# Scoring half tiles with two groups of experts side by side, and moving the scaling and the squares

## What was changed

- In a half tile the output is now written to all 128 partitions of layer 0's row buffer: ACT copies the two halves of the bank crosswise into `tmp_b`, each scaled by the gate's weight, and one DVE instruction scales the bank and adds. Both halves of the partitions then hold the same 64 rows. In layer 1 ACT makes one scaled copy, and the DVE instruction covers 64 partitions.
- A second table, `emb_two`, holds experts 0 to 3 in the lower half of the partitions and 4 to 7 in the upper. ACT loads it once all tokens are scattered, into the buffer they came from. A half tile is scored with four products against this table. The weight and the negated scores of the upper half are made in the places where they are used.
- The squares of slot i are now made by ACT in slot i+1, after the relu and, in the loops, after the copy of the next x. Layer 1's first slot makes those of the last slot of layer 0.
- In layer 1's second slot the copy of the next x stands ahead of the gate's exponentials.
- The bounds of layer 0 (`tables`) are computed inside both branches of the fast/general choice, ahead of the jump out of it.
- At the layer change the rank matmuls stand after the third chunk of the second product, not after the second.

```diff
--- before.py
+++ after.py
@@ -153,6 +153,8 @@
         dot_out = [x[:, at:at + DM] for x in spare for at in range(0, x.shape[1], DM)]
         assert len(dot_out) == E
         tau_c = sb("tau_c", [P, 2])
+        emb_two = x_tok[:, :, :].rearrange("p j c -> p (j c)")[:, 0:E // 2 * DM]
+        s_emb_two = sem("s_emb_two")
 
 
         w1_sb = sb("w1_sb", [P, 2 * KC * FF])
@@ -200,6 +202,8 @@
         s_pool0 = sem("s_pool0")
         s_const = sem("s_const")
         s_iota = sem("s_iota")
+        s_tab_fast = sem("s_tab_fast")
+        s_tab_gen = sem("s_tab_gen")
         s_general = sem("s_general")
         s_small = sem("s_small")
         s_gw = sem("s_gw")
@@ -991,6 +995,14 @@
 
                 act.dma_start(emb, expert_emb.rearrange("e d -> (e d)").partition_broadcast(P)).then_inc(s_emb_ld, 16)
 
+            def load_emb_halves():
+
+                act.wait_ge(x_binned, 1)
+                for at, es in ((0, slice(0, E // 2)), (UNIT, slice(E // 2, E))):
+                    act.dma_start(emb_two[at:at + UNIT, :],
+                                  expert_emb[es, :].rearrange("e d -> (e d)").partition_broadcast(UNIT))\
+                        .then_inc(s_emb_two, 16)
+
             def first_copy():
 
                 act.wait_ge(x_tile[0], EARLY * TILE_DMAS)
@@ -1074,15 +1086,19 @@
                         act.wait_ge(L.d, i + (1 + FIRST))
                         nc.scalar.activation(d8_out[:, :], d8[:, :], ACT.Exp, accum_out=e_sum[:, :]).then_inc(L.ex, 1)
 
-                def high_sums(i):
-
+                def other_sums(i):
+
+                    act.wait_ge(L.sc, i + (1 + FIRST))
                     act.wait_ge(L.mm2, i + (1 + FIRST))
                     act.wait_ge(L.y, i + FIRST)
-                    nc.scalar.activation(tmp_b[0:UNIT, :], banks[4][UNIT:P, :], ACT.Copy).then_inc(L.yt, 1)
-
-                def squares(i):
-                    act.wait_ge(L.y, i + (1 + FIRST))
-                    act.wait_ge(L.row, i + FIRST)
+                    if n == 0:
+                        nc.scalar.activation(tmp_b[UNIT:P, :], banks[4][0:UNIT, :], ACT.Copy, scale=scale[0:UNIT, :])
+                    nc.scalar.activation(tmp_b[0:UNIT, :], banks[4][UNIT:P, :], ACT.Copy,
+                                         scale=scale[UNIT:P, :]).then_inc(L.yt, 1)
+
+                def squares_before(L, i):
+                    act.wait_ge(L.y, i + FIRST)
+                    act.wait_ge(L.row, i + (FIRST - 1))
                     nc.scalar.activation(y_sq, y_sb, ACT.Square, accum_out=y_norm[:, :]).then_inc(L.sq, 1)
 
                 if n == 0:
@@ -1095,22 +1111,25 @@
                     act.sem_inc(L.yt, 1)
                     emb_squares(range(2, E))
                     nc.scalar.activation(emb_root, emb_ss, ACT.Sqrt).then_inc(s_emb_rt, 1)
+                    load_emb_halves()
                     fills(range(0, 1))
-                    squares(0)
                 else:
                     act.sem_inc(L.xt, 1)
                     relu_full(0)
+                    squares_before(layers[0], end)
                     act.wait_ge(x_tile[1], EARLY * TILE_DMAS)
                     x_copy(L, 1)
                     act.sem_inc(L.yt, 1)
                     fills(range(0, 1))
                     gate_exps(0, 0)
                 relu_full(1)
-                gate_exps(1, 1)
+                if n == 0:
+                    gate_exps(1, 1)
+                    squares_before(L, 1)
                 next_copy(2)
+                if n == 1:
+                    gate_exps(1, 1)
                 act.sem_inc(L.yt, 1)
-                if n == 0:
-                    squares(1)
                 fills(range(1, E // 2))
                 if n == 1:
                     next_weights(layers[0], E - 1 + BUFS, end)
@@ -1119,16 +1138,16 @@
                         relu_full(i)
                         gate_exps(i, e)
                         next_copy(i + 1)
+                        if n == 0:
+                            squares_before(L, i)
                         act.sem_inc(L.yt, 1)
-                        if n == 0:
-                            squares(i)
                     with act.Fori(mid, end) as i:
                         relu_half(i)
                         gate_exps(i, e)
                         next_copy(i + 1)
-                        high_sums(i)
                         if n == 0:
-                            squares(i)
+                            squares_before(L, i)
+                        other_sums(i)
                     if n == 0 and e < E - 1 or n == 1 and e < E - BUFS:
                         next_weights(L, n * E + e + BUFS, end)
 
@@ -1308,7 +1327,7 @@
                 dve.wait_ge(L.xt, i + FIRST)
                 squares_turned(x_g).then_inc(L.t1, 1)
 
-            def tables(n, L):
+            def tables(n, L, link):
 
                 dve.wait_ge(L.counts, 1)
                 total, fill_to = banks[7][:, 0:E], tab_f[:, FILL_ROW, :]
@@ -1355,7 +1374,7 @@
 
             def experts(n, L, slots0):
                 dve.wait_ge(L.table, 1)
-                STEP_LINKS = 13 if n == 0 else 19
+                STEP_LINKS = 14 if n == 0 else 19
                 at, no = 0, 0
 
                 def here(i):
@@ -1371,7 +1390,7 @@
                     issue(ins)
                     dve.wait_ge(L.link, STEP_LINKS * at + no)
 
-                def gate_weights(i, e, row):
+                def gate_weights(i, e, row, half):
 
                     if n == 1:
                         mine = pay[:, bass.ds(row, 1), :].rearrange("p o c -> p (o c)")
@@ -1402,7 +1421,11 @@
                         chain(V.tensor_scalar(g_tmp4[:, 1:2], e_sum[:, :], 1e-9, None, ALU.add))
                         chain(V.scalar_tensor_tensor(out=g_tmp4[:, 2:3], in0=e_sig[:, :], scalar=1.0,
                                                      in1=g_tmp4[:, 1:2], op0=ALU.add, op1=ALU.mult))
-                    V.reciprocal(scale[:, :], g_tmp4[:, 2:3]).then_inc(L.sc, 1)
+                    if half:
+                        issue(V.reciprocal(scale[UNIT:P, :], g_tmp4[0:UNIT, 2:3]))
+                        V.reciprocal(scale[0:UNIT, :], g_tmp4[0:UNIT, 2:3]).then_inc(L.sc, 1)
+                    else:
+                        V.reciprocal(scale[:, :], g_tmp4[:, 2:3]).then_inc(L.sc, 1)
                     dve.wait_ge(L.sc, i + (1 + FIRST))
                     if n == 1:
                         ids = mine[:, E + 1:E + 2]
@@ -1427,8 +1450,9 @@
                     dve.wait_ge(L.mm2, i + (1 + FIRST))
                     dve.wait_ge(L.yt, i + 1)
                     y_free(i)
-                    chain(V.tensor_tensor(y_sb[0:UNIT, :], banks[4][0:UNIT, :], tmp_b[0:UNIT, :], ALU.add))
-                    V.tensor_scalar(y_sb[0:UNIT, :], y_sb[0:UNIT, :], scale[0:UNIT, :], None, ALU.mult).then_inc(L.y, 1)
+                    rows = P if n == 0 else UNIT
+                    V.scalar_tensor_tensor(out=y_sb[0:rows, :], in0=banks[4][0:rows, :], scalar=scale[0:rows, :],
+                                           in1=tmp_b[0:rows, :], op0=ALU.mult, op1=ALU.add).then_inc(L.y, 1)
 
                 def y_rows(i):
 
@@ -1439,20 +1463,28 @@
                     chain(V.tensor_reduce(r1[:, 0:1], cmp1[:, :], AX.X, ALU.add))
                     V.tensor_tensor(sidx[:, :], r1[:, 0:1], r1[:, 1:2], ALU.add).then_inc(L.pos, 1)
 
-                def next_scores(i):
+                def next_scores(i, half):
 
                     dve.wait_ge(L.y, i + (1 + FIRST))
                     V.memset(pad_v[:, 0:1], 0.0)
                     ids = pay[:, bass.ds(i + 1, 1), 2 * E:2 * E + 1].rearrange("p o c -> p (o c)")
                     issue(V.tensor_scalar(r1[:, 4:5], ids, 0.0, None, ALU.is_gt))
                     issue(V.tensor_tensor(pre1[:, :], pre1[:, :], hot1[:, :], ALU.add))
-                    for e in range(E):
-                        t_ = V.tensor_tensor_reduce(dot_out[e], y_sb, emb[:, e * DM:(e + 1) * DM], 1.0, 0.0,
+                    if half:
+                        dve.wait_ge(s_emb_two, 32)
+                    table, scored_here = (emb_two, E // 2) if half else (emb, E)
+                    for e in range(scored_here):
+                        t_ = V.tensor_tensor_reduce(dot_out[e], y_sb, table[:, e * DM:(e + 1) * DM], 1.0, 0.0,
                                                     ALU.mult, ALU.add, dot[:, e:e + 1])
                     chain(t_)
                     dve.wait_ge(L.yc, i + (1 + FIRST))
                     neg = y_row[:, DM:DM + E]
-                    chain(V.tensor_tensor(neg, dot[:, :], emb_inv, ALU.mult))
+                    few = E // 2
+                    if half:
+                        issue(V.tensor_tensor(neg[0:UNIT, 0:few], dot[0:UNIT, 0:few], emb_inv[0:UNIT, 0:few], ALU.mult))
+                        chain(V.tensor_tensor(neg[0:UNIT, few:E], dot[UNIT:P, 0:few], emb_inv[UNIT:P, few:E], ALU.mult))
+                    else:
+                        chain(V.tensor_tensor(neg, dot[:, :], emb_inv, ALU.mult))
```

(12 more changed lines are left out.)

## The computation

```python
# first mixture: x is the attention's output, one row of 512 per token
logits = x @ w_gate
e_idx = np.argmax(logits, axis=1)
gate_w = softmax(logits)[np.arange(N), e_idx]
eom = 1.0 / (1.0 + np.exp(-(x @ w_output_gate)))
for e in range(E):
    mask = e_idx == e
    h = np.maximum(x[mask] @ w1[e], 0.0)
    out[mask] = gate_w[mask, None] * eom[mask, e, None] * (h @ w2[e])
# second mixture: x is the first one's output
xn = x / (np.linalg.norm(x, axis=-1, keepdims=True) + 1e-06)
en = expert_emb / (np.linalg.norm(expert_emb, axis=-1, keepdims=True) + 1e-06)
logits = xn @ en.T / tau
expert_idx = np.argmax(logits, axis=1)
# then as above, with gate_w alone
```

## Baseline

| what | value |
|---|---|
| time, median of 3 runs | 1032.52 us (1030.95 to 1033.49) |
| profiled execution, its own time | 1030.28 us |
| its span in the trace | 1028.4 us |
| granted TensorE clock, share of full | 0.993 |
| PE busy | 983.0 us (96%) |
| DVE busy | 663.7 us (65%) |
| ACT busy | 341.3 us (33%) |
| POOL busy | 190.0 us (18%) |

### Profiler output for the unedited kernel

The page is one execution under the profiler, slowest core; times in us unless marked ns, Lnnn a source line. Parts: engine busy times, 40 slices in busy tenths (PEclk is TensorE's granted clock), DMA queues, the critical chain, the costliest instruction groups (busy, mean ns, idle before and its releaser), DMA issues.

```text
span 1028.4 us, 25270 instructions
## 1 busy us (share of the span) xinstructions
PE 983.0 (96%) x6666; PEld 688.8 (67%) x6666; DVE 663.7 (65%) x2707; ACT 341.3 (33%) x1087; POOL 190.0 (18%) x406
## 2 busy tenths in 40 slices
PE   4999999999999999999999998999999999999993
PEld 3788888877656757675767675665757665676771
DVE  6788888866887877688677768544454435435332
ACT  3877777744232222222222222012121212112111
POOL 1122222421122111122111132201110111111011
PEclk9999999999999999999999999999999999999997
DMA  9976658765133515151515150456524345211100
GB/s 175 228 177 149 154 144 229 276 246 148 43 112 118 188 43 189 42 187 44 190 40 195 42 201 23 88 194 209 186 82 160 95 137 189 55 32 40 37 20 14
DMA packets 148576, 131.65 MB, mean 128 GB/s; under 512 B 96204, under 2 KB 121100, under 8 KB 146320
## 3 DMA queue, kind: packets, MB, share of 16 engines
q1 hardware_dynamic: 123136, 51.42, 21.8%
q10 hardware_dynamic: 17376, 57.75, 15.3%
q0 software_dynamic: 7984, 21.56, 6.0%
HBM read 102.52 MB, written 26.92 MB: 126 GB/s over the span
## 4 chain that ended last, share of the span: by engine, by line
PE 50%; issue 24%; DMA 12%; POOL 5%; DVE 4%; POOLq 1%; ACT 1%; SPq 0%; ACTq 0%; DVEq 0%
PE bank L1634 13%; PE bank L1644 13%; DMA bins<-q_in,sidx 11%; PE bank L1528 7%; PE bank L1580 5%; PE bank L1619 4%; PE bank L1756 4%; PE bank L1732 3%; POOL q_in L878 3%; POOL pad_p L821 2%; PE bank L1546 1%; DMA bins<-x_tok,sc_i 1%; DMA gates_w<-n_moe_w_output_gate_dram 1%; PE bank L1740 0%; POOL x_g L657 0%
## 5 line engine op out<-in xcount | busy, mean ns | idle before, releaser
L1634 PEld LDWEIGHTS bank<-x_gt,w_sb 128*128 128x128 f32 x1856 | 210.3, 192 | 8.3 <-issue 8.2
L1634 PE MATMUL bank<-x_gt,w_sb 128*128 128x128 f32 x1856 | 214.3, 277 | 0.1
L1644 PE MATMUL bank<-w_sb,h_t 128*128 128x512 f32 x464 | 204.2, 593 | 0.1
L821 POOL TENSOR_TENSOR pad_p<-zeros 128x1 f32<-128x1 f32 x159 | 34.8, 219 | 764.5 <-DVE y_two L1424 229.6
L1644 PEld LDWEIGHTS bank<-w_sb,h_t 128*128 128x128 f32 x464 | 86.2, 191 | 97.1 <-issue 96.6
L1049 ACT ACTIVATE h_t<-bank 128x256 f32<-128x256 f32 x168 | 61.5, 383 | 248.2 <-PE bank L1634 238.2
L1288 DVE STREAM_TRANSPOSE x_st<-x_g 128x512 f32<-128x512 f32 x66 | 73.1, 1108 | 53.1 <-DMA pay<-bins 42.4
L1634 PEld LDWEIGHTS bank<-x_gt,kv 128*128 128x128 f32 x832 | 94.2, 192 | 5.2 <-issue 3.5
L1634 PE MATMUL bank<-x_gt,kv 128*128 128x128 f32 x832 | 95.9, 276 | 0.8 <-ACT x_gt L987 0.8
L1644 PE MATMUL bank<-kv,h_t 128*128 128x512 f32 x208 | 93.4, 602 | 0.0
L1086 ACT ACTIVATE y_two<-y_two 128x512 f32<-128x512 f32 x32 | 20.2, 631 | 189.6 <-DVE y_two L1424 149.7
(11 more groups left out here) (206 smaller groups left out, 1359.5 us busy)
## 6 DMA issues: line engine op xcount, KB each, us to landing
w_sb<-in_moe_w_dram ACTq DMA_DIRECT2D x18, 2048.0 KB, 11.3
kv<-in_moe_w_dram ACTq DMA_DIRECT2D x8, 2048.0 KB, 8.5
x_g<-bins SPq DMA_DIRECT2D x388, 32.0 KB
w_sb<-in_moe_w_dram SPq DMA_DIRECT2D x4, 2048.0 KB, 15.4
q_in<-in_q_dram SPq DMA_DIRECT2D x24, 256.0 KB, 3.8
kv<-in_k_dram SPq DMA_DIRECT2D x24, 256.0 KB, 4.5
kv<-in_v_dram SPq DMA_DIRECT2D x24, 256.0 KB, 3.4
kv<-in_moe_w_dram SPq DMA_DIRECT2D x2, 2048.0 KB, 13.4
```

Source lines behind the costliest of these rows:

```text
L821: return nc.gpsimd.tensor_tensor(pad_p[:, at:at + 1], zeros[:, 0:1], zeros[:, 0:1], ALU.add)
L1634: m_ = T.matmul(banks[k][:, f * P:(f + 1) * P], w1[:, c * FF + at:c * FF + at + P], x_gt[:, c, :], start=(c == 0), stop=(c == KC - 1))
L1644: m_ = T.matmul(banks[4][:, :], h_t[:, c, :], w2[:, c * DM:(c + 1) * DM], start=(c == 0), stop=(c == FC - 1))
```

## Expected

TensorE, busy for 96% of the span, was taken as the bound, so only its gaps could be won: 5.5 + 1.0 + 0.8 + 0.5 = 7.8 us, lowered to 7.3, giving 1025.2 us, between 1022.5 and 1029.0.

## On the chip

Run time stayed within half a per cent, up by 0.22%.

The changed kernel takes 1034.49 us (median of 22 runs, 1031.81 to 1037.35), the kernel before 1032.11 us (22 runs, 1030.11 to 1035.27). The ratio is 1.0022, 95% interval 1.0014 to 1.003: slower by 2.4 us, where 7.3 us less were forecast.

The account below looks back on a forecast made before the run.

Parts of the forecast that it names:

- work in slack: Extra vector operations, second activation copy of about 0.6 us and second table's load were said to fall into slack, unpriced.
- the way to a slower end: Start of layer 0: ScalarE waits to load the table until tokens are scattered; first fill, tile 2 late; 1037 us; chance 0.04.
- Its other half: In the slower end, VectorE, bound to the next slot's squares, delays every half tile by about 1 us.
- the tables moved ahead of the jump: Start of layer 0: the tables start one earlier, but TensorE waits for nothing there; counted as zero.
- Half tiles that follow half tiles: Layer 0: three pairs each lose 1.84 us of waits for one-hot rows and relu; 5.5 us, all counted.
- The layer change: Between the layers: the rank's 1.00 us wait for the last half tile's scores goes, through half scoring and later place.
- The wait for x in the same slot: Layer 1's second slot: x's copy ahead of the gate exponentials removes TensorE's 0.8 us wait for x.
- The end: Very end of the kernel: the scaling pass of 0.48 us disappears from the output chain; counted as 0.5 us.

## Looking back

### Why the prediction was wrong

The forecast was 7.3 us less, 1025.2 us; measured were 2.4 us more, 1034.49 us against 1032.11. Of the 9.3 us between forecast and measurement 6.35 us are one misplaced load; the other 2.9 us are spread over the rest of the change, most of them over the half tiles and the layer change, whose gains came out smaller.

**The main cause: the load of the second table was counted as work in slack.** It stood in ScalarE's program ahead of the first fill of a bin, waited for the last scatter of tokens, and then put 1 MB of reads in front of that fill. SyncE loads tile 2 of layer 0 only when the fill has landed, and tile 2 had no slack at all in the kernel before: its x was copied by 248.7 us of the span, and TensorE began it at 248.73. With the load, TensorE waited 5.34 us there and ran the next product in 9.10 us instead of 7.41. The kernel before with this load alone took 1038.99 us, 7.0 us more. The changed kernel with the load moved behind the fill took 1028.14 us, 6.35 us less, and faster than the kernel before by 0.4% (3.8 us; 1031.98 us beside it).

**The mechanism was in the prediction, as the way to a slower end, and its price was not worked out.** The prediction gave a slower end a chance of 0.04, and named how it would come: ScalarE waits for the scatter, the first fill and tile 2 come late. To see that it would bite, two rows of the old trace were needed: the fill issued at 235.95 us, and the copy of tile 2's x that started at 248.05 us and ran 0.63 us to TensorE's start at 248.73. A step with no slack gives every delay ahead of it to the end. Its other half, that VectorE would be held by the next slot's squares in every half tile, did not happen: half tiles behind a full tile took 8.84 to 8.99 us (8.82 to 9.03 before), and the last one of the layer 10.14 us (10.21 before).

**The step that failed is the sentence that put the table load, with the other new work, into slack.** It gave the load no price and no reason: none of the rows it rests on is from the start of layer 0, where the first fill stands behind the load in ScalarE's program. That TensorE waits for nothing at the start of layer 0, which the prediction says beside it, means only that tile 2 was in time, not that it could be later. What the prediction counted as zero on that ground, the tables moved ahead of the jump, was itself worth about nothing, as counted: with the tables put back alone the kernel took 1034.64 us, and with both the load and the tables put back 1028.58 us, against 1028.14 us with the load alone.

**Half tiles that follow half tiles: right in kind, a little too large.** Three pairs of half tiles at 1.84 us, 5.5 us, were forecast, as if the waits of the second half went wholly. The second half of a pair went from 10.7 us to 9.33, 9.38 and 9.18 us, 1.3 to 1.5 us each, some 4.2 us. The wait for the relu went wholly; 0.28 to 0.44 us of the wait for the one-hot rows stayed in each. In the same stretch 0.9 us were lost at another place: the last full tile's rank waits 1.10 us for its one-hot rows, where it waited 0.18 us. The whole stretch from slot 3 to the last half tile is 3.4 us shorter, and 3.6 to 3.8 us in the traces of the three other kernels with half scoring.

**The layer change: the wait went, and what it gave was lost again two slots later.** From the first product of layer 1 to the second slot's, 18.20 us became 15.21 us (kernel before, then after; the middle row of the first is the part of slot 0's second product behind the old wait):

```profile
630.05 7.41 PE L1634 MATMUL bank<-x_gt,kv 128*128 128x128 f32 x64
...
641.32 7.09 PE L1644 MATMUL bank<-kv,h_t 128*128 128x512 f32 x12
648.25 7.31 PE L1634 MATMUL bank<-x_gt,w_sb 128*128 128x128 f32 x64
```

```profile
633.57 7.39 PE L1670 MATMUL bank<-x_gt,kv 128*128 128x128 f32 x64
...
648.78 7.31 PE L1670 MATMUL bank<-x_gt,w_sb 128*128 128x128 f32 x64
```

That is more than the forecast 1.0 us, but part of it is the clock of this one pair of runs. Behind the old wait the kernel before ran its 12 records in 7.09 us at a granted clock of 0.76. The kernel before with the load added ran the same 12 records in 5.40 us behind a wait of 1.06 us, and the stretch took 16.55 us. In the kernels with the new layer change it took 15.21 us twice, and 16.84 us twice, where the first product took 9.02 us instead of 7.39. Without a slow product on either side the gain is 1.34 us, with one on each side 1.36 us. But TensorE is then ahead of ScalarE, which issues three fills and two weight loads ahead of the relu of slot 2; this relu now comes 2.47 us late (2.36 to 2.43 us in the three other kernels with this change). In ScalarE's timeline of the changed kernel these are the gate's exponential, the fills and the first relu of slot 2 (start, us, queue or engine, line, operation, [idle before <-releaser]):

```profile
665.08 0.21 ACT L1087 ACTIVATE d_out<-d 128x8 f32<-128x8 f32 x1 [2.48 <-DVE d L1416]
...
665.90 2.87 ACTq L677 DMA_DIRECT2D bins<-none  x3
...
672.14 1.21 ACT L1061 ACTIVATE h_t<-bank 128x256 f32<-128x256 f32 x4 [6.76 <-issue]
```

From the exponential to the relu it is 7.06 us; in the kernel before the same stretch, from 662.31 to 669.44, was 7.13 us. ScalarE did not become slower; TensorE came earlier. The wait for x in the same slot, 0.8 us, is gone as forecast. Over the stretch from the last half tile of layer 0 to slot 3 of layer 1 the net gain is 1.34 us in this pair of runs (57.46 and 56.12 us), where 1.8 us were forecast for the two waits. It is not shown that anything of it stays: the three other kernels with this layer change took 57.70, 59.41 and 57.68 us there, and the kernel before with the load added 59.02 us.

**The end: about right.** From ScalarE's copy of the last half tile to the issue of the last output it was 3.27 us (1012.61 to 1015.88) and is 2.91 us (1014.91 to 1017.82): 0.36 us instead of 0.5.

So in the profiled runs the terms that were counted brought 5.1 us of the 7.8, and the load that was counted as slack took 6.1 us. By the medians, with the load behind the fill, all the rest of the change brought 3.8 us.

**What stays open.** The profiled runs differ by 1.67 us and the medians by 2.4. The 22 runs of the changed kernel spread over 5.5 us, and their mean granted clock goes with the time, from 0.991 at 1031.81 us to 0.985 at 1037.35 us. How many of its waits are followed by a slow stretch seems to differ from run to run: behind the last scores of layer 0 TensorE waits 1.42 to 1.45 us in all four kernels with the new code, and the product after that took 7.39 us in two of the traces and 9.02 us in the other two. No two of these traces are of the same kernel, so chance and the edits are not told apart. Nor was it tried apart how much of the load's price is the wait for the scatter and how much the 1 MB ahead of the fill: with the load added alone the fill is issued 3.29 us later than in the kernel before (239.24 us) and takes 3.6 us more to land.

### What to carry to other kernels

Before a new DMA is put into a program's prologue, find what stands behind it in the same engine's program and follow that to the bounding engine: a small transfer that gates a tile may have no slack though nothing waits for it yet. Put bulk loads that are needed late (here first read at 297.8 us, some 60 us later) behind the small ones that are needed now. A wait that is taken away helps only until the next producer that the bounding engine now overtakes, so read the following slots too. And a gain of 1 to 2 us that is read from one pair of traces may be a slow product that happened in one of them: look for it in a second trace before it is counted.

### What was not expected of the hardware

- Short waits of TensorE cost more than their length, but not always. Behind a wait of 5.34 us the product of 64 records took 9.10 us at a mean granted clock of 0.81, so part of it at the lower of the two levels, 1.2 instead of 2.4 GHz; behind 1.80 us, with the load and the tables put back, it took 9.04 us, also at 0.81; behind 0.59 us, with the load moved alone, 7.41 us at 1.00. Behind waits of 2.36 to 2.47 us at the relu of layer 1's slot 2, in four kernels, the second product (16 records) took 7.13 us twice at a granted clock of 1.00 and 8.83 us twice at 0.81. Behind the last scores of layer 0, with the load moved alone and with both edits undone:

```profile
628.05 0.39 PE L1719 MATMUL bank<-hot,before 128*128 128x8 f32 x2 [1.42 <-DVE hot L1492]
...
628.52 7.39 PE L1670 MATMUL bank<-x_gt,kv 128*128 128x128 f32 x64
```

```profile
629.71 0.39 PE L1716 MATMUL bank<-hot,before 128*128 128x8 f32 x2 [1.45 <-DVE hot L1492]
...
630.18 9.02 PE L1667 MATMUL bank<-x_gt,kv 128*128 128x128 f32 x64
```

- A fill of 133 KB took 2.5 us to land in the kernel before and 6.3 us behind 1 MB of table reads. Issued ahead of them it took 4.1 us in one kernel (2.5 us ahead, at 235.03 us) and 2.7 us in another (0.6 us ahead, at 237.66 us); what made the first of these slower was not tried.
- The jump out of the attention part left VectorE idle for 5.2 to 5.7 us in every trace. The Trainium skill, "Runtime: NRT & Kernel Launch", section "Instruction fetch mechanics", says that a taken branch to a target outside the fetched window must load that page first; the idle time would fit it, but no run here shows the fetch itself.
